# Late joins, two seams and a prologue: reordering small work around TensorE in a three-stage kernel

### What does this kernel compute?

```python
# attention: state is 48 x 48 for every head
for t in range(S):
    y[:, :, t] = np.einsum('bhd,bhde->bhe', q[:, :, t], state)
    v_old = np.einsum('bhde,bhd->bhe', state, kt)          # kt: k / |k|
    state = state + bt * np.einsum('bhd,bhe->bhde', kt, vt - v_old)
# spatial block
h = gelu(x @ w_in); u, v = h[..., :512], h[..., 512:]
v_s = np.einsum('ts,bsd->btd', w_sg, layer_norm(v) * g_ln) + b_sg[None, :, None]
x = x + (u * v_s) @ w_out
# channel mix
xk = mu_k * x + (1.0 - mu_k) * x_prev                      # x_prev: one token back
xr = mu_r * x + (1.0 - mu_r) * x_prev
k = np.maximum(xk @ w_k, 0.0)
out = sigmoid(xr @ w_r) * (k * k @ w_v)
```

### Which lines change?

Attention: the three parts of the norms go behind the right sides, the last join and the low parts; the second lane's attention product goes behind the last growth. Prologue: the zeroing of the padding of `kq[0]` is shared by VectorE and GpSimd at the start, the load of `kq` goes ahead of the third block, the second lane's first coefficients go from GpSimd to ScalarE, and each lane's first join follows its own spread. First seam: the first two tiles of `x` and `w_in` are split within attention's last step, and the wait for the stores goes into the spatial block. Second seam: `w_k` and the first tile of `xk` are split in the last batch of the spatial block, in the places of `w_in` and `x_tile`; the splitting of `w_v` and `w_r` moves from GpSimd into the first tile of the channel mix, on ScalarE and VectorE.

```diff
@@ attention, sync
+            sp.wait_ge(zeroed[0], 2)
+            load_kq(0)
             load_block(2)
-            sp.wait_ge(zeroed[0], 1)
-            load_kq(0)
...
-            sp.wait_ge(y_stored, NST * NS)
+            assert NST * NS == keep["n_stores"]
@@ attention, gpsimd (first_coefficients is removed with its calls)
+            nc.gpsimd.memset(kq[0][96:128], 0.0).then_inc(zeroed[0], 1)
+            pool.wait_ge(zeroed[0], 2)
...
-            for e in range(2):
-                first_coefficients(e)
@@ attention, vector
+            def weights_low(c):
+                w_hi, w_lo = keep["w_in"]
+                dve.wait_ge(in_hi, c + 1)
+                nc.vector.tensor_tensor(w_lo[:, c, :], weights[0][0][:, c, :], w_hi[:, c, :].bitcast(fp32), ALU.subtract)
+
+            def tile_low(t):
+                x_hi, x_lo = keep["x_tile"]
+                dve.wait_ge(keep["x_hi"], t + 1)
+                nc.vector.tensor_tensor(x_lo[:, t], xT[:, :, 1 + t * P:1 + (t + 1) * P], x_hi[:, t].bitcast(fp32),
+                                        ALU.subtract).then_inc(keep["x_lo"], 1)
...
-                    spread_first_step(0, True)
-                    spread_first_step(1, True)
                 for lane in LANES:
+                    if not advance:
+                        spread_first_step(lane, True)
                     if prepare:
                         join(q, L0, lane)
                     if advance:
                         update(i, lane)
+                if not prepare:
+                    weights_low(0)
...
                     if advance and lv == L0 + 1:
                         read_scores(i, 0)
+                        if not prepare:
+                            weights_low(1)
                     if advance and lv == L0 + 2:
                         read_scores(i, 1)
+                        if not prepare:
+                            weights_low(2)
+                            tile_low(0)
+                            tile_low(1)
...
                         right_side(q, 0)
                         right_side(q, 1)
+                    if parts and lv == NL - 2:
+                        parts[0]()
+                    if parts and lv == NL - 1:
+                        parts[1]()
                     if prepare and lv == NL - 1:
                         low_part(q, 0)
                         low_part(q, 1)
-                    if parts and lv > L0 + 1:
-                        parts[lv - L0 - 2]()
+                    if parts and lv == NL - 1:
+                        parts[2]()
...
+            nc.vector.memset(kq[0][32:64], 0.0).then_inc(zeroed[0], 1)
             early(0)
             total(0, 0)
             total(0, 1)
-            for e in range(2):
-                last = nc.vector.memset(kq[0][(2 * e + 1) * 32:(2 * e + 2) * 32], 0.0)
-            last.then_inc(zeroed[0], 1)
@@ attention, scalar
-            coefficients(0, 0, 0)
-            coefficients(0, 0, 1)
+            for lane in LANES:
+                for e in range(2):
+                    coefficients(0, lane, e)
...
+            for t in range(2):
+                nc.scalar.activation(keep["x_tile"][0][:, t], xT[:, :, 1 + t * P:1 + (t + 1) * P], ACT.Copy).then_inc(keep["x_hi"], 1)
@@ attention, tensor
                         attend(i, 0)
-                        attend(i, 1)
...
                         grow(q, lv, 1)
+                if advance:
+                    attend(i, 1)
@@ spatial, scalar
                 normalised(b, n.CH - 1)
+                if isinstance(b, int):
+                    act.wait_ge(keep["late_in"], 16 * 3)
+                    for k in range(n.KT):
+                        key_weights_hi(k)
+                    for k in range(n.KT):
+                        first_keys_hi(k)
                 for i in range(n.CH):
                     if i == HT and not isinstance(b, int):
+                        act.wait_ge(keep["y_stored"], keep["n_stores"])
@@ spatial, vector
                 z_part(b, n.CH - 1)
+                if isinstance(b, int):
+                    dve.wait_ge(z_lo, n.B * n.CH)
+                    for k in range(n.KT):
+                        first_keys(k)
+                    for k in range(n.KT):
+                        key_weights_lo(k)
...
                         turned(b, i)
+                        if isinstance(b, int) and i < n.KT:
+                            first_keys_lo(i)
@@ channel mix (GpSimd's program is removed)
-    MIX_AT = (3, 6)
+    MIX_AT, FIRST_MIX_AT = ((5, 7), (3, 6)), 2
...
-            first_tile(0)
-            for k in range(1, n.KT):
-                first_tile(k)
-                first_tile_lo(k - 1)
-            first_tile_lo(n.KT - 1)
...
                     if f > 0:
                         square_lo(t, f - 1)
+                    if t == 0 and f < LAST:
+                        value_weights_lo(f + 1)
+                    elif t == 0 and f == LAST:
+                        dve.wait_ge(wr_hi, 1)
+                        nc.vector.tensor_tensor(w_r[1][:], raw_r, w_r[0][:].bitcast(fp32), ALU.subtract).then_inc(wr_lo, 1)
+                    if t == 0 and f == FIRST_MIX_AT - 1:
+                        difference(0)
+                        mix(0, 1)
+                    elif t == 0 and f == FIRST_MIX_AT:
+                        mixed_lo(0, 1)
```

More of the change, by code:

```diff
@@ L54, in sb @@
             return ctx.enter_context(nc.sbuf_tensor(name, shape, dt))
+        ib16 = sb("ib16", [P, NLANE, n.H, P], fp16)
+        inv_t = [sb(f"inv_t{j}", [P, NLANE, n.H, P], fp16) for j in range(2)]
         level_mask = sb("level_mask", [P, NL, HD], fp16)
@@ L82, in attention @@
         neg_b = [sb(f"neg_b{i}", [P, NLANE, n.H, P]) for i in range(2)]
-        ib16 = sb("ib16", [P, NLANE, n.H, P], fp16)
         inv = [keep["joined"][:, NV - 1 + j] for j in range(2)]
-        inv_t = [sb(f"inv_t{j}", [P, NLANE, n.H, P], fp16) for j in range(2)]
         joined = {lv: keep["joined"][:, lv - L0] for lv in range(L0, NL - 1)}
@@ L95, in attention @@
         state = sb("state", [P, NLANE, n.NP, P])
-        y_last = sb("y_last", [P, NLANE, P])
+        y_last = keep["y_last"]
         kq_in = [sem("kq_in_even"), sem("kq_in_odd")]
@@ L122, in attention @@
         scores_done, scores_ready = lane_sems("scores_done"), lane_sems("scores_ready")
-        y_done, y_read, y_stored = lane_sems("y_done"), lane_sems("y_read"), sem("y_stored")
+        y_done, y_read, y_stored = lane_sems("y_done"), lane_sems("y_read"), keep["y_stored"]
         in_hi = sem("in_hi")
@@ L342, in invert_blocks @@
                 nc.gpsimd.sem_inc(low_step, 1)
[L344 to L350, removed]
             def with_ones(q, lane, e):
@@ L624, in _ @@
             step(NS - 1, prepare=False)
[L625 to L628, removed]
         @block.scalar
@@ L973, in spatial @@
     AHEAD = 2
+    TC = bank[0].shape[1]
     ctx = ExitStack()
@@ L984, in parts @@
             return sb(name + "_hi", shape, fp32r), sb(name + "_lo", shape, fp32r)
+        sb("place_of_x_tile", [P, 4, n.KT, P])
+        vg = sb("vg", [P, VR, n.FH])
+        x_tile = keep["x_tile"]
         w_in, w_sg, w_out = keep["w_in"], parts("w_sg", [P, n.CH, n.S]), parts("w_out", [P, n.FT, n.DM])
-        x_tile = parts("x_tile", [P, 2, n.KT, P])
         u = sb("u", [P, n.CH, n.FH])
-        vg = sb("vg", [P, VR, n.FH])
         z = parts("z", [P, n.CH, n.FH])
@@ L998, in spatial @@
         out_in, out_hi, out_lo = sem("out_in"), sem("out_hi"), sem("out_lo")
-        x_hi, x_lo, half_ok = sem("x_hi"), sem("x_lo"), sem("half_ok")
+        x_hi, x_lo, half_ok = keep["x_hi"], keep["x_lo"], sem("half_ok")
         h_done, h_read, s_done, s_read = sem("h_done"), sem("h_read"), sem("s_done"), sem("s_read")
@@ L1003, in spatial @@
         centred, z_hi, z_lo = sem("centred"), sem("z_hi"), sem("z_lo")
+        k_hi, k_diff, k_mixed, xk_hi = sem("k_hi"), sem("k_diff"), sem("k_mixed"), sem("xk_hi")
         order, ahead = [("h", i) for i in range(2, 2 * n.CH)], [("h", 0), ("h", 1)]
@@ L1116, in normalised @@
                 nc.scalar.activation(z[0][:, i, :], vg[:, i % VR, :], ACT.Copy, scale=rstd[:, i % 2:i % 2 + 1]).then_inc(z_hi, 1)
-            x_part(0, 0)
-            x_part(0, 1)
             act.wait_ge(keep["weights_in"], 16 * (keep["n_weights"] - 1))
@@ L1122, in _, with key_weights_hi, first_keys_hi @@
                 nc.scalar.activation(w_sg[0][:, c, :], raw_sg[:, c, :], ACT.Copy).then_inc(w_hi, 1)
+            def key_weights_hi(k):
+                nc.scalar.activation(keep["w_in"][0][:, k, :], keep["late"][0][0][:, k, :], ACT.Copy).then_inc(k_hi, 1)
+            def first_keys_hi(k):
+                act.wait_ge(k_mixed, k + 1)
+                nc.scalar.activation(keep["xk0"][0][:, k, :], keep["xk0_mixed"][:, k, :], ACT.Copy).then_inc(xk_hi, 1)
             def batch(b):
@@ L1220, in add, with first_keys, key_weights_lo, first_keys_lo @@
```

(97 more changed lines are left out.)

### What did one profiled run look like?

How to read it: one execution, slowest core, us unless ns; L and a number is a source line. 1 busy time by engine, 2 the same in 40 slices (tenths; PEclk the granted TensorE clock), 3 DMA queues, 4 the chain that set the end, 5 groups by cost and what they waited for, 6 DMA issues and landing times. The chain is left out here.

```text
span 908.4 us, 18889 instructions
## 1 busy us (share of the span) xinstructions
PE 813.1 (90%) x7618; PEld 705.5 (78%) x7618; DVE 564.2 (62%) x1018; ACT 389.4 (43%) x794; POOL 284.2 (31%) x418
## 2 busy tenths in 40 slices
PE   1389899998999999589999999999579999999998
PEld 1388788887888888578888888888557888888886
DVE  7968887788887867574263363363496636474442
ACT  5546755567555675352231241140144324243321
POOL 5956678666786551040020020020260000000000
PEclk9989999999999999899999999999879999999999
DMA  4513443234331353140000000000000000000000
GB/s 115 146 40 66 96 101 83 62 66 97 100 71 39 68 149 119 45 165 1 1 0 0 0 0 0 0 1 1 1 0 1 35 8 27 36 1 35 1 35 35
DMA packets 24446, 41.99 MB, mean 46 GB/s; under 512 B 9904, under 2 KB 14640, under 8 KB 23216
## 3 DMA queue, kind: packets, MB, share of 16 engines
q1 hardware_dynamic: 24368, 40.90, 16.7%
HBM read 34.30 MB, written 4.72 MB: 43 GB/s over the span
## 5 line engine op out<-in xcount | busy, mean ns | idle before, releaser
L659 ACT ACTIVATE joined<-bank 128x512 f16<-128x512 f32 x96 | 53.8, 593 | 112.8 <-PE bank L772 112.8
L1167 POOL TENSOR_TENSOR rstd<-vareps,neg_half 128x1 f32<-128x1 f32 x24 | 23.7, 986 | 193.7 <-DVE vareps L1189 193.7
L1430 ACT ACTIVATE kr<-bank 128x512 f32<-128x512 f32 x48 | 28.4, 594 | 96.6 <-PE bank L927 96.6
L1520 DVE TENSOR_TENSOR sq<-kr 128x512 f32<-128x512 f32 x48 | 35.4, 739 | 52.4 <-ACT kr L1430 52.1
L925 PE MATMUL bank<-w_in_hi,x_tile_hi 128*128 128x512 f32 x144 | 57.4, 399 | 9.8 <-DVE x_tile_lo L1177 9.8
L664 ACT ACTIVATE inv_t<-bank 128x512 f16<-128x512 f32 x120 | 65.3, 606 | 0.4 <-PE bank L776 0.4
L484 DVE TENSOR_TENSOR joined<-bank,level_mask 128x512 f16<-128x512 f32 x96 | 62.7, 685 | 4.1 <-PE bank L760 2.9
L354 POOL TENSOR_TENSOR ib<-neg_b,id 128x512 f16<-128x512 f32 x46 | 58.2, 1293 | 18.3 <-DVE neg_b L475 15.7
L749 PE MATMUL bank<-kq 48*128 48x128 f32 x384 | 31.7, 311 | 33.2 <-DMA kq<-in_kq 19.5
L760 PE MATMUL bank<-joined,ib 128*128 128x64 f16 x960 | 47.4, 195 | 14.4 <-POOL ib L354 8.8
L1150 ACT ACTIVATE gT_hi<-bank 128x512 fp32r<-128x512 f32 x24 | 13.9, 597 | 108.0 <-PE bank L1063 108.0
(11 more groups left out here) (176 smaller groups left out, 2236.2 us busy)
## 6 DMA issues: line engine op xcount, KB each, us to landing
kq<-in_kq SPq DMA_DIRECT2D x24, 384.0 KB, 6.0
k_row<-in_k_row SPq DMA_DIRECT2D x12, 512.0 KB, 4.2
raw<-in_k_block SPq DMA_DIRECT2D x12, 384.0 KB, 3.9
v_row<-in_v_row SPq DMA_DIRECT2D x12, 384.0 KB, 3.5
out_dram<-o_sb SPq DMA_DIRECT2D x6, 768.0 KB, 3.3
raw<-in_w_sg SPq DMA_DIRECT2D x1, 2304.0 KB, 8.8
raw<-in_w_in SPq DMA_DIRECT2D x3, 512.0 KB, 5.8
raw<-in_w_k SPq DMA_DIRECT2D x1, 1536.0 KB, 6.5
```

The costliest lines, as they stand in the source:

```text
L659: nc.scalar.activation(blocks(inv[q % 2][:, lane], lv, 0), packed(bank_a[lane], lv), ACT.Copy).then_inc(inv_ready[lane], 1)
L1430: nc.scalar.activation(kr[:, f % 2, :], banks.of("k", n.KF * t + f)[:, 0:TC], ACT.Relu).then_inc(k_read, 1)
L1520: nc.vector.tensor_tensor(sq[:, f % 2, :], kr[:, f % 2, :], kr[:, f % 2, :], ALU.mult).then_inc(sq_ok, 1)
```

### How long did it take before?

| | |
|---|---|
| time, median of 3 | 909.74 us (909.35 to 910.35) |
| the profiled execution | 910.22 us, span 908.4 us |
| TensorE busy | 813.1 us (90%) |
| VectorE, ScalarE, GpSimd busy | 564.2, 389.4, 284.2 us |
| prologue | 0 to 32 us; TensorE then waits 8.8 us for `ib` (GpSimd, L354) before its first join |
| attention steps | to 375.6 us |
| first seam | TensorE stands from 375.6 to 383.05 us |
| second seam | TensorE stands from 650.8 to 659.85 us, and again to 665.44 us |

### What was expected?

The prediction took TensorE as the bound almost everywhere, the gain coming from its idle time and slow clock. Terms of 12 + 4 + 6.5 + 3 = 25.5 us gave 884 us, range 875 to 893.

### What happened to the run time?

The kernel now needs 3.2% less time.

The changed kernel takes 881.30 us (median of 4, 879.05 to 882.18); the kernel before, beside it, 909.69 us. The ratio is 0.9683, with a 95% interval of 0.9667 to 0.9699: 28.4 us or some 3% faster. The profiled execution has a span of 880.4 us against 908.4 us.

The account below looks back on a forecast made before the run.

Parts of the forecast that it names:

- Second seam: Start of the channel mix: TensorE's 13.0 us of waits shrink to the 1.2 us barrier, half-rate matmuls go; net 12 us.
- The charge of 2 to 3 us for VectorE's new work: Second seam: late gates from VectorE's added work in the last batch and first tile, taken off the gain.
- Attention steps: Attention's 11 steps: ScalarE's queue, not TensorE, is late at inv_t; the earlier join gives 3 us in all.
- the earlier join: Attention steps: the join coming earlier gives about 0.3 us a step, 3 us in all.
- Prologue: Before the first join: memset and coefficients leave the queues, norms start 4 us earlier, the join some 6.5; net 6.5 us.
- The 2.3 us counted for the coefficients on GpSimd: Prologue: coefficients of 2.30 us stand in GpSimd's queue ahead of the first join.
- First seam: Before the spatial block: two tiles and the stores' landing leave the 7.5 us wait, 3.77 us of store issue stays; net 4 us.
- the sum of 25.5 us: Whole kernel: second seam 12, first seam 4, prologue 6.5 and attention steps 3, giving 884 us.
- The rival: Last batch and first tile: VectorE's extra 8 and 10 us delay gates and squares, ending at 912 us; slower given 0.02.

### Why was the prediction right, and where its steps failed?

The forecast was 884 us, 875 to 893, and the kernel takes 881.3, down from 909.7. The main cause of the 28 us is that VectorE's operations between two products of TensorE no longer run beside GpSimd, which is worth 13.3 us, 8.3 at the second seam and 5.0 in the attention steps. The stretch from the last residual add of the spatial block's third batch to the end of the span takes 320.1 us with the old second seam put back, 311.8 with GpSimd's splitting taken out of it but nothing prepared ahead, and 305.4 with the whole change: preparing keys and weights ahead adds 6.4 us to the 8.3. In the attention steps the late norms are worth 6.4 us, of which 5.0 also come when the norms stay where they were and GpSimd's products are made later. No run puts the first seam or the whole prologue back alone; those two terms are read from the traces.

The terms of the sum, against the stretches of the trace:

- *Second seam, 12 us forecast, 14.6 measured.* That the waits of 13.0 us would shrink to the barrier was right: 1.5 us is left, and the granted clock, 0.57 in the 20 us after the seam before, is 1.00 in the same place. The charge of 2 to 3 us for VectorE's new work was too high: at equal clock the last batch takes 1.1 us longer, and the first tile makes TensorE wait 0.4 us, less than the 0.8 before. The step that failed is the reason given, that the first tile's low part comes late because it is begun after the block has started. It is begun late, but more than half of the wait was something else: with GpSimd's splitting taken out and nothing prepared ahead, TensorE waits 6.0 us and no longer 13.0. Seven operations of VectorE's chain, 0.7 us each alone, took 1.2 to 2.3 us because each waited for an instruction of GpSimd, 7.8 us more in all. The forecast had the removal of GpSimd's program before it and gave it no price.
- *Attention steps, 3 us forecast, 7.7 measured.* Half of this step was right and is shown: the moved attention product is worth nothing (put back alone, steps 1 to 9 take 245.14 us against 245.11), because ScalarE's queue and not TensorE sets when the last copy of `inv_t` is done; ScalarE reaches that copy without idle time before it. The step that failed is the size of the earlier join, put at 0.3 us a step without a row for it. With the norms put back alone steps 1 to 9 take 251.52 us, so the late norms are worth 6.4 us, 0.6 us in most steps. The norms held the join up by more than their own length: their first operation took 1.26 us beside GpSimd's products and 0.17 without. TensorE then waited 0.4 us for the join in most steps, and 0.2 us more for ScalarE's copy behind it; in the changed kernel both waits are gone. The other 1.7 us by which the steps of before are longer (253.26 against 251.52) are not shown to be the change. In the profile of before two of these steps had a granted clock of 0.94 and took 28.8 us each, where most took 27.7 to 28.1; in the later profiles all ran at the full clock. Of the 8.2 us of steps 1 to 9 the attention loses 0.5 again behind them, less than the 0.9 us by which equal code differs there.
- *Prologue, 6.5 us forecast, 2.8 measured* to the start of step 1 (3.9 to 5.4 in other executions of the same prologue). The norms do start early: the first one at 9.41 instead of 12.46 us. TensorE's first join starts 5.9 us earlier, close to the 6.5 said, but step 0 only 3.8 us earlier. The step that failed is to carry the first join's gain through: behind it VectorE's queue sets the pace, which works without a pause until 34.2 us, and TensorE's two longest waits there (2.2 and 1.3 us) are for VectorE's joins. The 2.3 us counted for the coefficients on GpSimd were not on that path; with them put back alone step 0 starts no later (46.74 us against 47.97). Some 2.4 us of the shortfall are chance of this one execution, told in the last section.
- *First seam, 4 us forecast, 2.9 measured.* The stores' issue of 3.76 us stays ahead of the barrier, as said, and TensorE still stands 6.0 us there. The step mis-sized is what the tiles and the landing of the stores would give: TensorE began 2.9 us after the issue before and begins 1.5 us after it now, the length of the barrier at the other seam. The third row's tile still waits (1.1 us of 2.3).

The windows of two steps of the kernel before, one at the full clock and one of the two others (columns as explained in the last section):

```profile
139.00:167.00 28.00, 25.46 (x450) 23.31 (x449) 22.82 (x47) 17.63 (x45) 19.92 (x33) 1.00 0.35 83
167.00:196.00 29.00, 26.98 (x454) 25.08 (x455) 22.55 (x50) 17.90 (x46) 20.26 (x34) 0.94 0.33 80
```

So the sum of 25.5 us came near 28 partly by luck: two terms were too small, by 7.3 us together, and two too large, by 4.8. The rival, VectorE holding up the gates until the waits come back, is not seen: its price is the 1.1 us of the last batch.

The Trainium skill's page "SBUF — State Buffer", section "Who interferes with whom", says that a VectorE instruction with two SBUF inputs contends with a GpSimd instruction that reads SBUF, while one with at most one SBUF input (outside VectorE's modes that use both ports) does not. The traces here agree: the first operation of the norms has two SBUF operands and took 1.26 us beside GpSimd's products for 0.17, while the two score masks before it (PSUM and one SBUF operand) took 0.68 us each beside the same products and 0.68 without them.

### What carries over to other kernels?

Before a wait for VectorE is answered by moving work ahead of it, compare the lengths of the operations in that chain with the same forms elsewhere. Where they are two to seven times as long and GpSimd is busy in the same stretch, as here, try first to take GpSimd's work away or to delay it: here that gave 8.3 us of 14.7 at one place and 5.0 of 6.4 at another. A wait is priced by the whole step, not by the first wait that shows it: here 0.4 us of waiting for a join was 0.6 us of most steps. And an engine that comes earlier to a join gives only what the next engine's queue can pass on, as in this prologue, where 5.9 us became 3.8.

### What did the runs show that was not expected?

The granted clock falls ahead of step 0, when TensorE has been mostly idle (0.24 us busy in the 2 us from 46 us on in the changed kernel's profile), and comes back after very different times. In that profile it stays at the lower level, 1.2 GHz, until past 57 us although TensorE is busy all the time from 48; with the moved attention product put back, where the code up to there is the same, TensorE is busy from 47 us and the clock is already coming back between 53 and 54 us. Windows of the changed kernel (length; busy times of TensorE, its weight loads, VectorE, ScalarE and GpSimd, with counts; granted clock, 1.00 at 2.4 GHz and 0.50 at 1.2 GHz; DMA share; GB/s):

```profile
52.00:54.00 2.00, 2.00 (x27) 1.78 (x26) 0.69 (x1) 0.40 (x1) 2.00 (x2) 0.50 0.11 14
54.00:56.00 2.00, 2.00 (x11) 2.00 (x11) 0.00 (x0) 0.09 (x1) 1.57 (x2) 0.50 0.16 23
56.00:57.00 1.00, 1.00 (x7) 1.00 (x7) 0.00 (x0) 0.00 (x0) 0.00 (x0) 0.50 0.83 200
57.00:58.00 1.00, 1.00 (x9) 1.00 (x9) 0.81 (x2) 0.00 (x0) 0.00 (x0) 0.82 0.87 307
```

Windows of the kernel with the attention product put back:

```profile
51.00:53.00 2.00, 2.00 (x27) 1.77 (x26) 0.69 (x1) 0.47 (x1) 2.00 (x2) 0.50 0.11 14
53.00:54.00 1.00, 1.00 (x10) 1.00 (x10) 0.00 (x0) 0.02 (x1) 1.00 (x2) 0.87 0.26 43
54.00:56.00 2.00, 2.00 (x21) 2.00 (x20) 1.16 (x3) 0.00 (x0) 0.50 (x1) 1.00 0.39 90
```

Step 0 took 31.42 us in the one and 29.99 in the other; it took 30.2 to 30.3 us in the other five profiles of changed kernels.

The prologue has a second such chance, and it is the overlap again. VectorE makes three products for the first norms, and GpSimd three others about the same time. VectorE's and GpSimd's, first in the changed kernel's profile, then with the attention product put back:

```profile
4.08 2.72 DVE L211 TENSOR_TENSOR raw<-raw 128x576 f32<-128x576 f32 x3 [1.09 <-DMA raw<-in_k_block]
5.19 3.02 POOL L211 TENSOR_TENSOR raw<-raw 128x576 f32<-128x576 f32 x3 [1.18 <-DMA raw<-in_k_block]
...
4.22 1.50 DVE L211 TENSOR_TENSOR raw<-raw 128x576 f32<-128x576 f32 x3 [1.23 <-DMA raw<-in_k_block]
5.56 2.93 POOL L211 TENSOR_TENSOR raw<-raw 128x576 f32<-128x576 f32 x3 [1.55 <-DMA raw<-in_k_block]
```

In the three profiles where GpSimd's first product began 0.03 to 0.04 us ahead of VectorE's third, that one took 1.6 us; in the five others, the kernel before among them, 0.35. In those three step 0 starts at 47.97 to 48.08 us, and at 46.74 to 46.97 in the other four of the changed prologue or nearly so.

These two, 1.2 us each, and the granted clock in the last batch of the spatial block (0.97 in the profiles of before, of the changed kernel and with the norms put back alone, 1.00 in the other five, worth 1.6 us) are the main reasons that equal code differs here by several us, and why stretches were compared and not the medians alone.
